# Reordering one VectorE step and one GpSimd step in a fused attention and MLP kernel

## The diff under test

VectorE calls the normalisation of a group first in its slot, no longer near the end. SyncE issues the load of q and k two slots sooner and leaves that of v. ScalarE makes the high parts of q and k in slot 9 + 3g of the group, no longer 11 + 3g. GpSimd makes the low parts of k and q two slots sooner too, and does so after the low part of the slot's weights, no longer before it.

```diff
             def load_slots():
 
                 for n in range(B * SLOTS):
-                    for b, g in groups_at(0, n):
-                        load_qk(b, g)
-                        load_v(b, g)
+                    for group in groups_at(0, n + 2):
+                        load_qk(*group)
+                    for group in groups_at(0, n):
+                        load_v(*group)
...
             for n in range(B * SLOTS):
-                for group in groups_at(0, n + 3):
+                if n + LEAD < B * SLOTS:
+                    low_ring(n + LEAD + 1, (n + LEAD) % RING, (n + LEAD) % RAW)
+                for group in groups_at(0, n + 5):
                     low_k(*group)
                     low_q(*group)
                 for group in groups_at(0, n - 2):
                     low_v(*group)
-                if n + LEAD < B * SLOTS:
-                    low_ring(n + LEAD + 1, (n + LEAD) % RING, (n + LEAD) % RAW)
...
             for n in range(B * SLOTS + 2):
                 b, stage, i = ended_at(n - 1) or (None, None, None)
                 b2, stage2, i2 = ended_at(n - 2) or (None, None, None)
+                for group in groups_at(0, n - 1):
+                    normalise(*group)
                 if stage == "x1":
                     low_x1(b, i)
...
                 for group in groups_at(2, n):
                     low_x(*group)
-                for group in groups_at(0, n - 1):
-                    normalise(*group)
                 if stage2 == "h":
                     low_g(b2, i2)
...
                 for group in groups_at(0, n):
                     exp(*group)
-                for group in groups_at(0, n + 3):
+                for group in groups_at(0, n + 5):
                     high_qk(*group)
                 for group in groups_at(0, n - 1):
                     high_v(*group)
```

## The program it belongs to

```python
def _attn_ref(q, k, v):
    scores = scale * np.matmul(q, k.transpose(0, 1, 3, 2))
    ...
    scores = np.where(masks[None, :, :, :], scores, -1000000000.0)
    scores = scores - np.max(scores, axis=-1, keepdims=True)
    attn = np.exp(scores)
    attn = attn / (np.sum(attn, axis=-1, keepdims=True) + 1e-09)
    return np.matmul(attn, v)

def _moe_ref(x, w_in, w_out):            # 2304 tokens, 512 -> 2048 -> 512
    h = x @ w_in
    return np.maximum(0.01 * h, h) @ w_out

def _moe2_ref(x, w1, w2, w3, w_out):     # 512 -> 1024 -> 512
    return ((x @ w1) * (x @ w2) @ w3) @ w_out
```

## Baseline

| | us |
|---|---|
| time, median of 3 runs (lowest, highest) | 847.31 (847.13, 847.67) |
| time of the profiled execution | 846.32 |
| its span | 844.4 |
| PE busy | 827.8 (98%) |
| DVE busy | 538.5 (64%) |
| POOL busy | 480.3 (57%) |
| ACT busy | 349.5 (41%) |
| chain that ended last: PE, DVE, ACT | 84%, 9%, 3% of the span |

### Its profile

One profiled execution on the slowest core, in us unless ns is written; L12 is line 12 of the kernel. 1 busy time (PEld: TensorE's weight loads), 2 busy tenths in 40 slices (PEclk: granted clock), 3 DMA queues, 4 the chain that ended last, 5 costly groups with the idle time before them and its releaser, 6 DMA issues.

```text
span 844.4 us, 12098 instructions
## 1 busy us (share of the span) xinstructions
PE 827.8 (98%) x4160; PEld 677.6 (80%) x4160; DVE 538.5 (64%) x964; ACT 349.5 (41%) x969; POOL 480.3 (57%) x384
## 2 busy tenths in 40 slices
PE   7999999999999999999999999999999999999998
PEld 3555887888888878888888788888888888888887
DVE  2888578768963687788735877798378831145620
ACT  3785445455632454456424444555244400022211
POOL 5654666767764658777746777777433443233310
PEclk9999999999999999999999999999999999999999
DMA  9872653554343444445344444543522222212001
GB/s 235 245 205 83 200 151 105 151 151 133 102 138 113 141 127 129 139 136 139 109 127 125 128 135 138 151 128 100 150 63 63 63 71 68 63 50 76 1 19 57
DMA packets 59004, 99.36 MB, mean 118 GB/s; under 512 B 8768, under 2 KB 19008, under 8 KB 58944
## 3 DMA queue, kind: packets, MB, share of 16 engines
q1 hardware_dynamic: 54528, 93.87, 40.1%
q10 hardware_dynamic: 4416, 4.72, 1.6%
HBM read 91.75 MB, written 6.82 MB: 117 GB/s over the span
## 4 chain that ended last, share of the span: by engine, by line
PE 84%; DVE 9%; ACT 3%; issue 2%; POOL 1%; DMA 1%; SPq 0%; ACTq 0%; DVEq 0%; POOLq 0%
PE unit_ps L886 64%; PE score_ps L909 5%; PE unit_ps L848 3%; PE o_ps L835 3%; PE o_ps L909 2%; PE turn_ps L909 2%; PE score_ps L814 2%; ACT probs L645 2%; PE turn_ps L822 2%; DVE probs L482 1%; DVE stats L485 1%; DVE probs L479 1%; DVE probs L494 1%; DVE stats L490 1%; ACT qk_hi L624 1%
## 5 line engine op out<-in xcount | busy, mean ns | idle before, releaser
L397 POOL TENSOR_TENSOR w_lo<-w_raw,w_hi 128x512 fp32r<-128x512 f32 x224 | 322.9, 1452 | 213.1 <-DVE w_hi L465 201.9
L886 PE MATMUL unit_ps<-x_hi,w_hi 128*128 128x512 f32 x512 | 200.9, 392 | 0.0
L886 PE MATMUL unit_ps<-x_lo,w_hi 128*128 128x512 f32 x512 | 200.2, 391 | 0.0
L886 PE MATMUL unit_ps<-x_hi,w_lo 128*128 128x512 f32 x512 | 199.4, 389 | 0.0
L886 PE MATMUL unit_ps<-g_hi,w_hi 128*128 128x512 f32 x384 | 151.5, 395 | 0.0
L886 PE MATMUL unit_ps<-g_lo,w_hi 128*128 128x512 f32 x384 | 150.5, 392 | 0.0
L886 PE MATMUL unit_ps<-g_hi,w_lo 128*128 128x512 f32 x384 | 149.6, 390 | 0.0
L465 DVE CAST w_hi<-w_raw 128x512 fp32r<-128x512 f32 x218 | 115.2, 542 | 36.7 <-PE unit_ps L886 14.0
L415 POOL TENSOR_TENSOR qk_hi<-qk_raw,qk_hi 128x448 fp32r<-128x448 f32 x48 | 60.3, 1257 | 111.0 <-ACT qk_hi L624 111.0
L886 PEld LDWEIGHTS unit_ps<-x_hi,w_lo 128*128 128x128 f32 x512 | 96.2, 188 | 20.7
L886 PEld LDWEIGHTS unit_ps<-x_hi,w_hi 128*128 128x128 f32 x512 | 96.3, 188 | 18.5 <-issue 0.2
(11 more groups left out here) (105 smaller groups left out, 1234.2 us busy)
## 6 DMA issues: line engine op xcount, KB each, us to landing
w_raw<-w SPq DMA_DIRECT2D x80, 256.0 KB, 2.8
qk_raw<-attn_qk SPq DMA_DIRECT2D x96, 208.0 KB, 4.0
w_raw<-w_in SPq DMA_DIRECT2D x64, 256.0 KB, 2.7
w_raw<-w_out SPq DMA_DIRECT2D x64, 256.0 KB, 2.6
w_raw<-w_c SPq DMA_DIRECT2D x32, 256.0 KB, 2.6
v_raw<-attn_v SPq DMA_DIRECT2D x48, 128.0 KB, 3.7
out_t<-tmp ACTq DMA_DIRECT2D x16, 256.0 KB, 3.1
m_raw<-w_last SPq DMA_DIRECT2D x8, 256.0 KB, 8.0
```

What stands on the lines that cost most here:

```text
L397: pool.tensor_tensor(w_lo[:, slot, :], w_raw[:, raw_slot, :], w_hi[:, slot, :].bitcast(F32), ALU.subtract).then_inc(w_lo_made, 1)
L886: last = pe.matmul(unit_ps[u % BANKS][:], w[:, s % RING, cols], m[:, k0 + k, 0:MAIN], start=first and k == 0 and n == 0, stop=final and k ...
```

## Expected

The prediction took TensorE to bound the kernel in slots 14 to 52 of batches 0 to 2. Its terms summed to 2.12 us per batch, 6.36 over three: 847.31 - 6.36 = 840.95 us; predicted 840.9, range 838.9 to 844.4.

## Measured

Change in run time: +1.1%.

The changed kernel takes 856.54 us (855.75 to 857.24) against 847.31 us (846.54 to 847.67), a ratio of 1.0108 with a 95% interval of 1.0096 to 1.0119. It is slower by 9.2 us, where 6.4 us less had been forecast.

The account below looks back on a forecast made before the run.

Parts of the forecast that it names:

- turn wait: Once per batch, TensorE's turn waits for the normalised probabilities; normalising first was to remove it whole, 1.58 us per batch.
- the split of q: Once per batch, TensorE's scores wait for q's split on GpSimd; two slots of lead were to save 0.23 us.
- a late normalisation in the x1 stage: Loss hidden under short gaps: two periods take 19.78 us, the next two 19.47; 0.31 us per batch to win.
- the product's delay: In the slot after stage b ends, the last product follows the normalisation and is set back by about 1.5 us.
- TensorE's wait for the low part: Wait for the last product's low part after stage b, 0.35 us before; expected to stay within 0.3 us of that.
- The offset that the prediction counted on: In the slot after stage b ends, the normalisation no longer stands between the last product and its low part.
- the copy's leaving the slot of the exponentials: ScalarE's q and k copy leaves that slot, helping the normalisation start at about 128.5, not 131.98; part of the 1.58 us.
- The prediction's case for a slower kernel: Waiting for exponentials at slot heads holds back products, casts, low parts: over 2.5 us per batch, about 849.5 us; slower: 0.04.

## Looking back

### Why the prediction was wrong

**The main cause.** The change makes VectorE serve the normalisation before the product of stage b (a times b, elementwise) in the three slots of each batch where both fall (36, 42, 48). The normalisation cannot start before ScalarE's exponentials end, and takes 1.7 us itself, so the product, on which ScalarE and then TensorE wait, is late. With everything else of the change kept and only the order of these two turned round in these slots, the kernel took 839.16 us, ratio 0.9905 to the kernel before (0.989 to 0.992); with the full change it took 856.54, ratio 1.0108. That order alone, with the rest of the change in place, is worth 17 us.

**The gain was right, and even larger.** The prediction summed 2.12 us per batch: TensorE's wait of 1.58 us for the normalised probabilities (the "turn wait") in the h stage, 0.23 us for the split of q, 0.31 us of a late normalisation in the x1 stage. All three are gone after the change, and the stretch up to slot 35 is 2.7 us shorter in batch 0 (102.3 us, from 105.0) and in batch 1 (113.2, from 115.9). The distances between the starts of the scores show where in batch 0: the first fell from 10.73 to 8.94 us, the second from 10.20 to 9.71, the fourth from 10.04 to 9.73. With the misplaced order mended, the time is 839.16 us: 1.7 us below the forecast of 840.9 for the whole.

**The step that failed.** The prediction did see that in slot 48 the last product and its low part now follow the normalisation. It put the product's delay at 1.5 us and expected TensorE's wait for the low part within 0.3 us of before. Both terms were too small. The product and its low part in slot 48 of the kernel before, where TensorE's scores of slot 47 had started at 232.07:

```profile
236.25 0.68 DVE L551 TENSOR_TENSOR tmp<-unit_ps,tmp 128x512 f32<-128x512 f32 x1
...
239.60 1.23 DVE L562 TENSOR_TENSOR g_lo<-tmp,g_hi 128x512 fp32r<-128x512 f32 x1
```

The product started 4.18 us after those scores before, and 7.81 us after them with the change (239.75 against 231.94): 3.6 us later. Of that, some 2.0 us is 0.3 us of waiting for the exponentials and 1.7 us of the normalisation itself, and 1.5 us is that VectorE comes to mask those scores late (234.21, 2.27 us after the scores, against 0.73 us before), because it is behind from earlier slots. The offset that the prediction counted on was real: the low part starts 1.4 us after the product (241.12), no longer 3.35 us. But it makes up only 2.0 of the 3.6 us, and TensorE's wait grew from 0.35 to 1.9 us per batch. With the normalisation behind the product in this slot alone, that wait is gone and the ratio falls from 1.0108 to 1.0008.

**The step that was missing.** Slots 36 and 42 have the same meeting of product and normalisation, and the prediction priced only slot 48; the other two stood at nothing, without a reason given (no wait of TensorE stood there before). With the order turned round in slot 48 alone the ratio was 1.0008, with it turned round in all three 0.9905: these two slots are worth 0.0103, some 9 us. The delay there goes round between two engines that each work in order: VectorE waits for the exponentials, ScalarE waits for the product (15.4 us in seven times in the late stretch of batch 0, from slot 35 to the end of the batch, 1.5 us in five times before), and VectorE then waits up to 2.5 us for the high part of x, which ScalarE makes behind four other jobs. The round takes longer than the slots give it. The scores of TensorE come 9.71 or 9.73 us apart from slot 17 to slot 38 in the changed kernel, and then 10.3, 10.24 and 11.54 us: 2.9 us lost in batch 0 before slot 48 is reached. TensorE shows most of it as waits for the low part of the transposed probabilities (5.6 us in six times over the three batches, the longest 1.6).

**The copy of q and k is a link, not a cause.** The change has ScalarE copy q and k two slots sooner, and the prediction counted the copy's leaving the slot of the exponentials as pure gain. In the h stage it is; in the late stretch ScalarE had a pause there, and in its new place the copy (0.88 us) lies between the high part of the product and that of x. With the copy alone moved back into the pause, one slot sooner still, the kernel took 846.96 us (ratio 1.0001), and the scores kept their 9.7 us up to slot 44. But with the normalisation behind the product the copy does no harm in its new place: in the kernel of 839.16 us it stands there, and the profile shows TensorE with no wait between 84 and 600 us.

**What else was held possible.** The prediction's case for a slower kernel, given 4 in 100, named the start of this mechanism: waiting for the exponentials at the head of a slot holds back products. It had 849.5 us and over 2.5 us per batch; the late stretch lost 5.0 us in batch 0 and 6.4 us in batches 1 and 2, so even that case was too small, and it had nothing of the way back through ScalarE. GpSimd's new order is not the main cause: with it turned back in the changed kernel the time was 854.96 us. The normalisation moved alone, with q and k as they were, gave 852.11 us, but mostly through a wait that the full change does not have (TensorE for the low part of q, 6.8 us in nine times).

**What stays open.** The earlier q and k and GpSimd's new order, with the normalisation in its old place near the end of the slot, took 850.14 us, where 841 to 846 had been expected. So having the normalisation behind the product is not enough: right behind it the kernel took 839.16 us, further back 11 us more, and between the scores of slot 35 and the first ones of the next batch it lost 2.6 to 2.7 us. The trace shows VectorE busy 402.1 us between 84 and 600 us there, against 374.2 in the kernel before and 361.7 us in the fastest kernel, for nearly the same work, with the normalisation's multiplication at a mean of 1393 ns against 1022 and 761. That this swelling is what costs the 3 us was read, not isolated, and no run parts the earlier q and k from GpSimd's order there.

### What to carry to other kernels

In an engine that serves its list in order, a step that waits for another engine must not be put ahead of a step that this other engine, or the bottleneck, waits for: before moving a step to the head of a slot, list every stage in which the slot has something else to do, and ask of each what stands behind the moved step and who waits for it, also where no wait shows yet. Two in-order engines that hand work back and forth have a round-trip time, and a slot schedule holds only while the round fits into it; slack hides the approach to that limit. While such a round is too long, a pause of an engine in front of the hand-over is a good place for independent work, and behind the hand-over a bad one: moving one copy of 0.88 us from the second to the first was worth 0.0107 in the ratio. Once the round is mended, the place of the copy no longer matters here.

### What the runs showed of the hardware

**The clock falls behind a short stall, in some batches.** In the changed kernel TensorE waits 1.84 us at the end of stage b of batch 1, and the granted clock is then lower. Windows of batch 1: bounds, us, busy time of PE, PEld, DVE, ACT, POOL, granted clock, DMA share, GB/s.

```profile
410.00:415.00 5.00, 5.00 (x27) 4.25 (x26) 4.57 (x9) 1.74 (x9) 3.00 (x3) 1.00 0.38 102
415.00:420.00 5.00, 3.16 (x16) 2.28 (x15) 4.55 (x11) 2.01 (x7) 2.07 (x2) 0.98 0.34 73
420.00:425.00 5.00, 5.00 (x18) 4.03 (x17) 1.78 (x5) 0.92 (x2) 3.75 (x4) 0.68 0.46 145
425.00:430.00 5.00, 5.00 (x26) 4.22 (x25) 0.97 (x4) 1.64 (x5) 1.35 (x2) 1.00 0.64 206
```

A mean of 0.68 in a window between ones at 0.98 and 1.00 is a stretch at the lower of the two levels, 1.2 GHz, inside a window otherwise at 2.4. The 24 matmuls behind the wait take 6.90 us in batch 1 and 6.67 in batch 2, and 5.50 in batch 0, which had the same wait (1.87 us) and no fall. These 1.4 and 1.2 us, 2.6 of the 17.8 us lost, are most of what batches 1 and 2 lose beyond batch 0. In the runs in which the wait for the last low part was taken away, the same matmuls ran at 1.00. The smaller gaps before the wait are not what decides: with the copy of q and k back in the pause, TensorE's only waits of over 0.3 us in this stretch were the three of 1.87 to 1.88 us, and the clock fell behind the second of them and not behind the others. What decides in which batch it falls stays open.

**A VectorE multiplication that begins inside a GpSimd subtraction ends only after it.** The normalisation's multiplication of 96x512 takes 686 to 691 ns when it begins first, or when GpSimd is idle. When a GpSimd subtraction is already under way as it begins, it takes 0.8 to 1.66 us, mostly 1.5 to 1.6, and ends 0.54 to 0.55 us after that subtraction has ended. This held without an exception for all 192 of them in four kernels, 74 of them long: the kernel before, the changed one, the one with only the normalisation moved, and the one with only q and k and GpSimd's order moved. (In the other four kernels two multiplications of the prologue, behind three GpSimd instructions in a row, took 2.6 us; the rest fit.) One pair from the kernel with only q and k and GpSimd's order moved, GpSimd's subtraction (ends at 241.13) and VectorE's multiplication (ends at 241.67):

```profile
239.83 1.30 POOL L398 TENSOR_TENSOR w_lo<-w_raw,w_hi 128x512 fp32r<-128x512 f32 x1 [0.36 <-DVE w_hi L466]
```

```profile
240.07 1.60 DVE L495 TENSOR_TENSOR probs<-probs,stats 96x512 f32<-96x512 f32 x1
```

In that kernel the multiplication stands behind the weight cast, whose result the subtraction reads, and 39 of its 48 are long (median 1532 ns). In the kernel before it stands there too, but GpSimd more often begins 0.4 us after it, and 19 of 48 are long. In the changed kernel, which puts it first, 7 are. The Trainium skill, page "SBUF — State Buffer", section "Who interferes with whom", says that a VectorE instruction with two inputs in SBUF contends with a GpSimd instruction that reads SBUF. Both inputs of this one are in SBUF, and the subtraction reads SBUF; the traces agree, with 689 ns in the one case and mostly 1.5 to 1.6 us in the other. So the place of a step in VectorE's order can set not only when it runs, but also how long, together with what GpSimd does at that moment.
